# Value rows kept in SBUF: tiles loaded once, windows copied by SBUF-to-SBUF DMA

### What does this kernel compute?

```python
k_sum = k.reshape(B, H, nb, 32, D).max(axis=3)
v_sum = v.reshape(B, H, nb, 32, D).mean(axis=3)      # value means per block of 32 tokens
scores_l = scale * q @ k.T, kept where |i - j| < 16
scores_s = scale * q @ k_sum.T + log(32)
a = softmax(concat([scores_l, scores_s]))
x = a @ concat([v, v_sum])                           # -> (1536, 512)
x = (silu(x @ w_gate) * (x @ w_val)) @ w_out         # 512 -> 1536 -> 512
h = x @ w_in                                         # 512 -> 2048
g = (a0 + a1 h + a2 h^2 + a3 h^3) / (1 + |b0||h| + |b1|h^2 + 1e-6)
out = g @ w_out2                                     # 2048 -> 512
```

### What does the change do?

Each value tile of 256 tokens is loaded once, in two halves of 128 tokens with one token per partition, in 256-byte head rows, and stays in SBUF in a part of the space of the gate and value weights (columns 512 to 1535 of the weight rows 0 to 5). The window of a group is then copied from there to its ring slot by one or two DMAs (44 in all), 2,048 bytes per token. The value means are matmuls on these tiles, with a wider averaging matrix, and the value tiles leave the four slots of q and k. The weights go in four parts instead of three: the two loaded during attention are now 256 and 256 columns (before 256 and 512), and 1,024 columns are loaded after the last window has landed (before 768).

```diff
+        v_nat = [gv_raw[:, n, 4 * P:4 * P + 2 * DM].rearrange("p (s n) -> p s n", s=2) for n in range(V_TILES)]
...
-        W_PARTS = [(0, 2 * P), (2 * P, F1 // 2), (F1 // 2, F1)]
+        W_PARTS = [(0, 2 * P), (2 * P, 4 * P), (4 * P, 8 * P), (8 * P, F1)]
...
-        tiles = [half[:3] for _, half in order if half[3] == 0]
+        tiles = [half[:3] for _, half in order if half[3] == 0 and half[0] != "v"]
...
+        def window_pieces(g):
+            b, i = divmod(g, NG)
+            pieces, row = [], 0
+            while row < TK:
+                half, p = divmod(window_start(i) + row, P)
+                rows = min(P - p, TK - row)
+                pieces.append((row, rows, b * NTILE + half // 2, half % 2, p))
+                row += rows
+            return pieces
...
             def load_values(g):
                 if g >= VS:
                     sp.wait_ge(o_ready, g - VS + 1)
-                ks = window_start(i)
-                sp.dma_start(v_win[0:TK, g % VS, :].rearrange("p (h d) -> p h d", h=H),
-                             v[b, :, ks:ks + TK, :].rearrange("h t d -> t h d")
-                             ).then_inc(v_in[g % VS], 16)
+                for row, rows, n, s, p in window_pieces(g):
+                    sp.wait_ge(v_nat_in[2 * n + s], 16)
+                    sp.dma_start(v_win[row:row + rows, g % VS, :], v_nat[n][p:p + rows, s, :]
+                                 ).then_inc(v_in[g % VS], 16)
+
+            def load_value_tile(n):
+                b, t = divmod(n, NTILE)
+                for s in range(2):
+                    at = t * TILE + s * P
+                    sp.dma_start(v_nat[n][:, s, :].rearrange("p (h d) -> p h d", h=H),
+                                 v[b, :, at:at + P, :].rearrange("h p d -> p h d")).then_inc(v_nat_in[2 * n + s], 16)
...
-                return max(free, need - (5 if what == "tile" else 3)), need, what, n
+                return max(free, need - (4 if what == "tile" else 3)), need, what, n
...
+            loads += [(-1, -1, "value tile", t) for t in range(NTILE)]
+            loads += [(b * NG - 6 + t, b * NG, "value tile", b * NTILE + t) for b in range(1, B) for t in range(NTILE)]
...
+            for s in range(VS):
+                sp.wait_ge(v_in[s], values_landed(N_G - VS + s))
             for i in range(2, len(W_PARTS)):
                 load_gate(i)
                 load_val(i)
...
+            def sum_values(b, t, r):
+                n = bank_of["v", b, 0, 0]
+                pe.wait_ge(v_nat_in[2 * (b * NTILE + t) + r], 16)
+                ...
+                for j in range(HP):
+                    last = mm(vs_part(n, j), avg[:, 2 * t + r, :], v_nat[b * NTILE + t][:, r, j * P:(j + 1) * P],
+                              start=(t + r == 0), stop=(t == NTILE - 1 and r == 1))
+                last.then_inc(v_summed, 1)
```

More of the change, by code:

```diff
@@ L94, in attention_and_two_layers @@
         gv_raw = raw[:, gv_at:gv_at + 2 * KT * F1].rearrange("p (m f) -> p m f", m=2 * KT)
+        V_TILES = B * NTILE
+        assert V_TILES <= 2 * KT and 4 * P + 2 * DM <= F1
+        v_nat = [gv_raw[:, n, 4 * P:4 * P + 2 * DM].rearrange("p (s n) -> p s n", s=2) for n in range(V_TILES)]
         out_at = FT2 * DM
@@ L137, in attention_and_two_layers @@
         masks = sb("masks", [P, 3, KEYS], BF16)
-        avg = sb("avg", [P, NTILE, NS])
+        avg = sb("avg", [P, NK, NS])
         bias = sb("bias", [P, 3, HP])
@@ L189, in attention_and_two_layers @@
         v_in = [sem(f"v_in{i}") for i in range(VS)]
+        v_nat_in = [sem(f"v_nat_in{n}") for n in range(2 * V_TILES)]
         qk_ready = sem("qk_ready")
@@ L302, in nat_read @@
         def nat_read(m):
-            kind, b, t = tile = tiles[m]
-            return (v_summed, NK * b + 2 * t + 2) if kind == "v" else (qk_ready, turned[(*tile, 1)] + 1)
+            return (qk_ready, turned[(*tiles[m], 1)] + 1)
         def by_parity(kind, b, t):
@@ L321, in window_start, with values_landed @@
             return min(max(TQ * i - WINDOW, 0), S - TK)
+        def window_pieces(g):
[7 more added lines that the diff above has]
+            return pieces
+        def values_landed(g):
+            return 16 * sum(len(window_pieces(e)) for e in range(g % VS, g + 1, VS))
         block = ctx.enter_context(nc.Block())
@@ L330, in load_tile @@
                     sp.wait_ge(*nat_read(m - NAT))
-                rows = {"q": q, "k": k, "v": v}[kind][b, :, t * TILE:(t + 1) * TILE, :]
+                rows = {"q": q, "k": k}[kind][b, :, t * TILE:(t + 1) * TILE, :]
                 if by_parity(kind, b, t):
@@ L339, in load_values @@
             def load_values(g):
-                b, i = divmod(g, NG)
                 if g >= VS:
                     sp.wait_ge(o_ready, g - VS + 1)
-                ks = window_start(i)
-                sp.dma_start(v_win[0:TK, g % VS, :].rearrange("p (h d) -> p h d", h=H),
-                             v[b, :, ks:ks + TK, :].rearrange("h t d -> t h d")
-                             ).then_inc(v_in[g % VS], 16)
+                for row, rows, n, s, p in window_pieces(g):
[8 more added lines that the diff above has]
+                                 v[b, :, at:at + P, :].rearrange("h p d -> p h d")).then_inc(v_nat_in[2 * n + s], 16)
             gate_cols = w_gate.rearrange("(m p) f -> p m f", p=P)
@@ L375, in _ @@
             loads += [by_need(max(g - VS + 1, -1), g + 1, "values", g) for g in range(N_G)]
-            for _, _, what, n in sorted(loads, key=lambda load: (load[0], load[1], load[2] == "tile", load[3])):
+            loads += [(-1, -1, "value tile", t) for t in range(NTILE)]
+            loads += [(b * NG - 6 + t, b * NG, "value tile", b * NTILE + t) for b in range(1, B) for t in range(NTILE)]
+            for _, _, what, n in sorted(loads, key=lambda load: (load[0], load[1], load[2] != "values", load[3])):
                 if what == "tile":
                     load_tile(n)
+                elif what == "value tile":
+                    load_value_tile(n)
                 else:
@@ L434, in _ @@
             nc.gpsimd.affine_select(out=avg[:], in_=avg[:], compare_op=ALU.is_ge, fill=0.0, base=0,
-                                    pattern=[[P, NTILE], [-BLOCK // 2, NS]], channel_multiplier=1).then_inc(const_step, 1)
+                                    pattern=[[P, NK], [-BLOCK, NS]], channel_multiplier=1).then_inc(const_step, 1)
             steps += 1
@@ L442, in _ @@
                 steps += 1
-            nc.gpsimd.affine_select(out=avg[:], in_=avg[:], compare_op=ALU.is_ge, fill=0.0, base=BLOCK // 2 - 1,
-                                    pattern=[[-P, NTILE], [BLOCK // 2, NS]], channel_multiplier=-1).then_inc(const_step, 1)
+            nc.gpsimd.affine_select(out=avg[:], in_=avg[:], compare_op=ALU.is_ge, fill=0.0, base=BLOCK - 1,
+                                    pattern=[[-P, NK], [BLOCK, NS]], channel_multiplier=-1).then_inc(const_step, 1)
             nc.gpsimd.memset(masks[0:TQ, :, TK:KEYS], log_parts[0]).then_inc(const_step, 1)
@@ L1007, in bank_copied @@
                 return [(q_copied, NK * b + 2 * t + r + 1)]
+            def sum_values(b, t, r):
+                n = bank_of["v", b, 0, 0]
+                pe.wait_ge(v_nat_in[2 * (b * NTILE + t) + r], 16)
+                if t + r == 0 and bank_before[n] is not None:
+                    for signal in bank_copied(bank_before[n]):
+                        pe.wait_ge(*signal)
+                for j in range(HP):
+                    last = mm(vs_part(n, j), avg[:, 2 * t + r, :], v_nat[b * NTILE + t][:, r, j * P:(j + 1) * P],
+                              start=(t + r == 0), stop=(t == NTILE - 1 and r == 1))
+                last.then_inc(v_summed, 1)
             def use_half(half):
                 kind, b, t, r = half
+                if kind == "v":
+                    sum_values(b, t, r)
+                    return
                 m = number[kind, b, t]
@@ L1014, in use_half @@
                     pe.wait_ge(nat_in[m % NAT], 16 * (m // NAT + 1))
[L1015 to L1019, removed]
+                n = bank_of[half]
+                if bank_before[n] is not None:
                     for signal in bank_copied(bank_before[n]):
                         pe.wait_ge(*signal)
[L1022 to L1028, removed]
                 for h in range(HP):
@@ L1074, in weigh_values @@
                 pe.wait_ge(pT_copied, g + 1)
-                pe.wait_ge(v_in[g % VS], 16 * (g // VS + 1))
+                pe.wait_ge(v_in[g % VS], values_landed(g))
                 if g % NG == 0:
```

### What does the profiler show before the change?

How to read it: one execution, slowest core, us unless ns; L and a number is a source line. 1 busy time by engine, 2 the same in 40 slices (tenths; PEclk the granted TensorE clock), 3 DMA queues, 4 the chain that set the end, 5 groups by cost and what they waited for, 6 DMA issues and landing times.

```text
span 639.2 us, 10288 instructions
## 1 busy us (share of the span) xinstructions
PE 625.1 (98%) x3718; PEld 510.8 (80%) x3719; DVE 384.7 (60%) x596; ACT 354.8 (56%) x723; POOL 361.8 (57%) x304
## 2 busy tenths in 40 slices
PE   7989999999999999999999999999999999999998
PEld 4776768888888888888888887888888888888886
DVE  4787742222242222242222269999889988888886
ACT  5987732222232222232222368887787777887775
POOL 4756844444444444444444456777777666677663
PEclk9999999999999999999999999999999999999999
DMA  9999896000000000000000050000010000100001
GB/s 247 213 213 215 232 387 278 1 0 0 0 1 0 0 0 0 0 0 0 0 0 0 20 211 0 3 1 0 1 66 2 1 0 2 43 24 0 1 2 66
DMA packets 56180, 35.61 MB, mean 56 GB/s; under 512 B 38224, under 2 KB 48464, under 8 KB 55632
## 3 DMA queue, kind: packets, MB, share of 16 engines
q1 hardware_dynamic: 56144, 35.13, 19.1%
HBM read 31.98 MB, written 3.15 MB: 55 GB/s over the span
## 4 chain that ended last, share of the span: by engine, by line
PE 87%; DVE 5%; DMA 3%; POOL 2%; ACT 1%; issue 1%; SPq 0%; DVEq 0%; ACTq 0%; POOLq 0%
PE psum L1127 16%; PE psum L1129 16%; PE psum L1128 16%; PE psum L1210 6%; PE psum L1212 6%; PE psum L1211 6%; PE psum L1100 5%; PE psum L1102 5%; PE psum L1101 5%; DMA raw<-in_moe_w_val 1%; PE psum L1088 1%; DMA arena<-in_v 1%; PE psum L1070 1%; DMA arena<-in_q 1%; PE psum L1035 1%
## 5 line engine op out<-in xcount | busy, mean ns | idle before, releaser
L1127 PE MATMUL psum<-xh,w_in 128*128 128x512 f32 (+1 forms) x480 | 187.3, 390 | 1.1 <-ACT arena L632 0.8
L1128 PE MATMUL psum<-xl,w_in 128*128 128x512 f32 (+1 forms) x480 | 186.8, 389 | 0.0
L1129 PE MATMUL psum<-xh,w_in 128*128 128x512 f32 (+1 forms) x480 | 186.8, 389 | 0.0
L479 POOL TENSOR_TENSOR w_o<-raw,w_o 128x512 fp32r<-128x512 f32 x84 | 108.7, 1295 | 118.4 <-ACT w_o L661 85.8
L878 DVE TENSOR_TENSOR arena<-psum,arena 128x512 f32<-128x512 f32 x36 | 24.9, 691 | 189.8 <-PE psum L1129 189.8
L479 POOL TENSOR_TENSOR w_in<-raw,w_in 128x1024 fp32r<-128x1024 f32 x35 | 83.9, 2397 | 73.3 <-ACT w_in L608 73.3
L1127 PEld LDWEIGHTS psum<-xh,w_in 128*128 128x128 f32 x480 | 90.1, 188 | 20.6 <-POOL w_in L479 1.2
L1129 PEld LDWEIGHTS psum<-xh,w_in 128*128 128x128 f32 x480 | 90.1, 188 | 18.7
L1128 PEld LDWEIGHTS psum<-xl,w_in 128*128 128x128 f32 x480 | 90.1, 188 | 18.6
L661 ACT CAST w_o<-raw 128x512 fp32r (+1 forms) x36 | 22.4, 624 | 125.8 <-PE psum L1102 125.8
L556 POOL TENSOR_TENSOR arena<-arena 128x512 f32<-128x512 f32 x48 | 62.3, 1298 | 44.0 <-ACT arena L735 44.0
(11 more groups left out here) (91 smaller groups left out, 1007.6 us busy)
## 6 DMA issues: line engine op xcount, KB each, us to landing
arena<-in_v SPq DMA_DIRECT2D x24, 192.0 KB, 5.9
arena<-in_moe_w_in SPq DMA_DIRECT2D x1, 4096.0 KB, 19.9
raw<-in_moe_w_out SPq DMA_DIRECT2D x1, 3072.0 KB, 12.2
out<-raw SPq DMA_DIRECT2D x12, 256.0 KB, 2.2
arena<-in_k SPq DMA_DIRECT2D x4, 512.0 KB, 5.7
raw<-in_moe_w_out SPq DMA_DIRECT2D x4, 512.0 KB, 9.4
raw<-in_moe_w_out SPq DMA_DIRECT2D x1, 2048.0 KB, 11.8
raw<-in_q SPq DMA_DIRECT2D x3, 512.0 KB, 6.5
```

The source lines that it names most:

```text
L479: nc.gpsimd.tensor_tensor(dst[LO], src, dst[HI].bitcast(F32), ALU.subtract).then_inc(lo_done, 1)
L1127: mm(bank, wh, xh[:, m, tok], start=(m == 0), stop=False)
L1128: mm(bank, wh, xl[:, m, tok], start=False, stop=False)
L1129: last = mm(bank, wl, xh[:, m, tok], start=False, stop=(m == KT - 1))
```

### How fast was the old version?

| | |
|---|---|
| median, lowest, highest of 3 runs | 641.63, 640.83, 641.67 us |
| profiled execution: its own time, and the span of its trace | 641.32 us, 639.2 us |
| TensorE matmul busy | 625.1 us (98%) |
| VectorE, ScalarE, GpSimd busy | 384.7, 354.8, 361.8 us |
| TensorE granted clock | 1.00 |
| DMA | 56,180 packets, 35.61 MB; 38,224 packets under 512 B |
| loads of value windows | 24 of 192 KB, median 5.9 us from issue to landing |

### What was predicted before the run?

The prediction took full DMA engines and nearly full TensorE to bound attention, and TensorE's own pace everything after. Start loss and removed waits gave 641.6 + 1.7 - 3.0 = 640.3 us, range 638.0 to 643.0.

### Did it help?

About level: a run takes 0.44% more time than it did.

The changed kernel takes 643.89 us (median of 6 runs, 643.42 to 646.04), the kernel before in the same job 641.40 us. The ratio is 1.0044, with a 95% interval of 1.0031 to 1.0058: slower by 0.44%, or some 2.8 us (the two medians lie 2.5 us apart).

What follows compares the result with a forecast made beforehand.

Steps and rivals of the forecast that it cites:

- Only TensorE's idle time in the first 80 us can be won or lost: Attention part: DMA engines full, TensorE nearly full; everything after it is TensorE at its own pace.
- Three waits of TensorE, 1.85, 0.39 and 0.78 us: Between 20 and 48 us and just behind: taken for late windows or instructions behind full DMA; nearly all 3.0 us go.
- The start would cost 1.7 us: Start: three value tiles in 256-byte packets take 7.5 us instead of 5.3; about 2.2 us delay, 0.54 us hidden.
- The way to the other side: Attention: two unnamed stalls stay, unrelated to DMA load, later start paid in full: 641.6 + 2.2 - 0.4 = 643.4 us.
- are needed later than they land: Weights: 1 MB moves from attention to behind it, its columns needed later than they land; nothing counted for that.

### Why was the prediction wrong?

**What slowed the kernel.** A window of 96 tokens mostly crosses two of the half tiles of 128 tokens, so the change turned 24 window loads into 44 copies, all issued in order by SyncE, which also issues the q, k and value tiles and the first weights. With one copy for each window instead (the same bytes, out of one half tile, so with shifted rows) the changed kernel takes 640.43 us, 1.0002 of the kernel before (0.9991 to 1.0013), against 1.0044 as it is. With 80 and 16 rows out of one half tile, which differs from that only in the count, it takes 1.0070 (1.0052 to 1.0088). With the idle time before the second q tile filled with matmuls on zeros, the mean clock at 0.997 or more in every execution of both, going from 44 copies to 24 takes the time from 643.26 us (1.0040) to 640.42 us (0.9995). So the 20 second copies are the main cause: 1.0044 less 1.0002, or 2.7 us of the 2.8. Late in attention each copy takes 0.53 to 0.59 us on SyncE where nothing holds it up, for 16 rows as for 80:

```profile
L361 SPq DMA_DIRECT2D arena<-raw x10: 533/590/3313, 46.9 to 59.9; - x10
```

That is the changed kernel between 46.9 and 61 us: minimum, median and maximum in ns for ten copies. SyncE's timeline for the windows late in attention, in the kernel before and in the changed kernel:

```profile
57.62 11.52 SPq L344 DMA_DIRECT2D arena<-in_v  x6
61.22 11.11 SPq L361 DMA_DIRECT2D arena<-raw  x12
```

In the first of these stretches SyncE is idle for 9.0 us, in the second for 3.0 us. Over 1 to 76 us (gaps of over 0.15 us between its instructions, one profiled execution each) 17.2 us of idle time became 4.7; with one copy for each window it is 11.0, although the value tiles are twelve loads instead of six there too. A queue that waits for its consumers runs ahead of them; one that is issuing nearly all the time is what they wait for. In the changed kernel TensorE began to weigh window 11 as it landed, and the first value weights were issued 4.5 us later than before.

This idle time orders the other kernels too. Where 9.4 us or more were left, the time was within 0.13% of the kernel before: 9.4 us with one copy for each window and the idle matmuls (0.9995), 12.0 us with the kernel before's own windows loaded in two pieces (1.0013). Where 5.0 us or less were left, it was 0.40% or more above: 5.0 us with the idle matmuls alone (1.0040), 4.9 us with two value tiles taken out of the start (1.0044), 3.6 us with 80 and 16 rows (1.0070), 2.4 us with the weights two windows earlier (1.0047), 0.9 us with 95 rows and one row (1.0133). The small packets put into the kernel before (16.1 us, 1.0026) are the exception, and there the start is what costs.

That the second copies cost the time is shown. That they do it through SyncE's issuing is read from the traces: no run issued them from another engine's queue.

**"Only TensorE's idle time in the first 80 us can be won or lost."** Right as a bound: 2.4 of the 2.5 us are lost by the first layer's start. But the prediction looked for what TensorE waited for and priced transfers alone. That is the step that failed: the count of DMAs and SyncE's time for them have no term in its sum (641.6 + 1.7 - 3.0 = 640.3 us). They cost 2.7 us, which makes 643.0; the rest is the gain of 3.0 us, which came to some 1.6 (below).

**Three waits of TensorE, 1.85, 0.39 and 0.78 us, would go with the small packets, for a gain of 3.0 us.** Two of the three were indeed for value windows. In the kernel before, window 4 was issued at 27.66 and landed 6.9 us later, at 34.6; its weighing started at 34.65, though the profile gave the wait to "issue". Window 7 landed at 42.8 and was weighed at 42.87. Both waits are gone in the changed kernel (group 7 waits 0.50 us for VectorE instead). The third, 0.78 us in the middle of the value means, is gone as well, and no run shows what it was. As time, they were worth less than their sum: with one copy for each window, the rest of the change came to +0.1 us in all. With +1.7 us for the start that leaves a gain of some 1.6 us, not 3.0, if the two add up.

**The start would cost 1.7 us,** since value tiles in 256-byte packets land 2.2 us later, of which another wait hides 0.5. The mechanism came as forecast, and larger at the place itself: the q tile was 3.1 us late, the clock halved behind it, and the first weighing of values was 4.9 us late. In time, the small packets alone, put into the kernel before, cost 1.7 us (1.0026, 1.0013 to 1.0040), the very term of the sum. Its q tile was 2.2 us late (20.36 against 18.14), as forecast; that the total agrees is in part luck, since the sum had neither the halved clock nor the later waits that took up part of the delay. In the changed kernel even that was not the binding delay. Filling the idle time with idle matmuls, with the clock at 1.00 in the profiled execution, left it at 643.26 us (1.0040). Taking two value tiles out of the start made the start as early as before and left 643.31 us (1.0044).

**The way to the other side** was that the two waits without a named cause stay, having nothing to do with the DMA load, and that the later start is paid in full: 643.4 us. The time is near it (643.89 us) by chance: both waits went.

**The weights "are needed later than they land".** True of the columns that moved behind attention. The first columns, which still load in attention, came late: in the profiled execution ScalarE waited 0.81 us for them, until 66.95 us (before: 0.21 us, until 64.55). Issued two windows earlier, in the kernel with the idle matmuls, they were in time, and the time stayed at 643.13 us (1.0047): this single load isn't the cause.

What stays open: the same split into two pieces cost the kernel before only 0.8 us (641.52 us, 1.0013, 1.0003 to 1.0024). A piece from HBM cost SyncE 0.31 to 0.52 us there, and 12.0 us of idle time were left, which fits, but is one execution. Why 80 and 16 rows out of one half tile came out above the changed kernel (1.0070 against 1.0044, intervals that just overlap) isn't explained. The clock may be part of it: all six executions had a mean of 0.994 to 0.997, as had half of the twelve with one copy, whose median was 0.7 us above that of the other half (640.74 against 640.07 us).

### What carries over to other kernels?

Before cutting a load into more and larger pieces, count the DMAs of the queue that issues them, put the issue time of one from the trace beside them, and compare with the time for which the issuing engine is idle: here 20 more copies took it from 11.0 to 3.6 us, and the changed kernel lost, although its packets fell by 8,500. Read this idle time from the gaps in the engine's timeline: the view of its waits also counts semaphore updates that fall within a DMA's own interval, and so comes out too large (25.0 us in the kernel before, with gaps of 17.2). Cut windows so that one DMA serves each, or leave them whole; tiles with the overlap stored twice, or aligned windows, would do the first, but no run here tried them. And a delay at the start need not show at the end, nor its repair: look for what paces the stretch as a whole.

### What did the runs show of the hardware?

- The time that a DMA takes on SyncE doesn't follow its size: 0.53 to 0.59 us for 16 rows of 2,048 bytes inside SBUF as for 80 (the second piece of a window takes the longer time), 0.51 us for 96, and 0.31 us for a whole window of 768 packets from HBM once the queue was clear (kernel before, from 62 us on). The copy of 16 rows landed 3.5 us after its issue (median of 20). The Trainium skill, in "Perfetto Trace Analysis", section "DMA Instruction — HWDGE (DVE, Sync)", says that the profiled interval of such an instruction begins when its semaphores are satisfied and leaves out the data movement; the two numbers agree with that.
- Behind a tile of 2,048 packets the next issue took 1.2 to 3.8 us in the changed kernel (3.31 us at 52.91, with a DMA share of 1.08 to 1.21), instead of 0.6: the issuing engine is held while the tile is under way. What holds it, a full queue for instance, no run isolates.
- Copies of 95 rows cost more than those of 96 or 80: they took SyncE 0.73 us or more each, and in the run with 95 and 1 rows the weights were issued at 68.2 us and the time rose by 1.3%. Against one copy of 96 rows it had 20 packets more for each split window (47,750 against 47,350), 21 more of them under 512 bytes (32,629 against 32,209). The Trainium skill, in "DMA: Bandwidth & Descriptors", section "Why a DMA increments its semaphore by 16 and not by 1", says that a DMA of this path runs on the largest number of engines up to 16 that divides the outer size of both its sides, with a completion write of each. By that 95 rows go to 5 engines, and one row, cut in 16, to 16: 95 + 5 + 16 + 16 packets instead of 96 + 16, which are the 20 and the 21 that were counted.
- TensorE's clock fell to 0.50 (1.2 GHz) after 2.63 us without a matmul in one execution and after 1.55 us in another kernel, and stayed at 1.00 after 2.85 us in a third: the length of the gap alone did not tell. Of six executions of the changed kernel the only one with a mean clock of 1.000 took 643.94 us, no less than the others.
